# Gates and roots of a fused attention kernel: the first batch's normalisation, joined running products, and the place of the next batch's roots

## The diff under test

In the first batch the gates of all three units are normalised before most of the running products; sums of squares of units 1 and 2 are computed on VectorE alone; units 1 and 2 go through the ten steps together; their decays move in one piece. The next batch's roots of the first batch's main loop all stand in chunk 4, and in chunks 1 and 3 the scores, transposes and k copies for the following chunk (first of a unit) go behind the outputs. The second unit's `w_squares` goes behind the first `copy_k`. In later batches the roots, `norm` and `write_w` of the next batch stand one chunk later. Counts and waits follow (`cum_count`, `decays`, `squares_of`).

```diff
# sync queue
-            load_a(0, 0)
+            for u in range(UNITS):
+                load_a(0, u)
...
-            for u in range(1, UNITS):
-                load_a(0, u)
...
             load_qk(0, 1)
+            load_qk(0, 2)
+            move_decay(0, 0, 0, 1)
             store_unit(0, 0)
             load_heads(0, 0)
             load_heads(0, 1)
             load_a(1, 0)
-            move_decay(0, 0, 0, 1)
-            load_qk(0, 2)
             store_unit(0, 1)
             load_heads(0, 2)
-            move_decay(0, 1, 1, 3)
+            load_heads(0, 3)
+            move_decay(0, 2, 1, NC - 1)
+            store_unit(0, 2)
+            load_heads(0, 4)
+            load_a(1, 1)
+            load_a(1, 2)
...
# ScalarE, main loop
-                    if c + 1 < GAINS:
+                    ahead = b or c % UNIT_CHUNKS != UNIT_CHUNKS - 1
+                    if ahead and c + 1 < GAINS:
                         copy_k(b, c + 1)
...
-                    if b and more and 1 <= c <= UNITS:
-                        if c == 1:
+                    if b and more and 2 <= c <= UNITS + 1:
+                        if c == 2:
                             magnitude(b + 1, UNITS - 1)
                             exp_tables()
-                        ln(b + 1, c - 1)
-                        guess(b + 1, c - 1)
-                    if b == 0 and c == 1:
+                        ln(b + 1, c - 2)
+                        guess(b + 1, c - 2)
+                    if b == c == 0:
                         w_squares(0, 2)
                         w_ln(0, 2)
                         w_guess(0, 2)
                     if b == 0 and c == 4:
-                        magnitude(1, 2)
+                        for u in range(UNITS):
+                            magnitude(1, u)
+                        exp_tables()
+                        for u in range(2):
+                            ln(1, u)
+                            guess(1, u)
+                    if b == 0 and c == NC - 1:
+                        ln(1, 2)
+                        guess(1, 2)
                     copy_x(b, c)
+                    if not ahead and c + 1 < GAINS:
+                        copy_k(b, c + 1)
...
                     if b == 0:
+                        if c in (1, 2):
+                            squares(1, c - 1)
                         if c == 3:
                             squares(1, 2)
-                        if c == 4:
-                            exp_tables()
-                            ln(1, 2)
-                            guess(1, 2)
-                        if c in (0, 1):
-                            squares(1, c)
-                        if c == 2:
-                            for u in range(2):
-                                magnitude(1, u)
-                            exp_tables()
-                            for u in range(2):
-                                ln(1, u)
-                                guess(1, u)
...
# ScalarE, ahead of the loop
-            for u in range(1, UNITS):
-                squares(0, u)
+            nc.scalar.preload_act_table_set("sqrt_and_others")
...
+            copy_k(0, 0)
             w_squares(0, 1)
-            copy_k(0, 0)
...
# VectorE
+            def first_sumsq(u):
+                dve.wait_ge(s_a[u], 16)
+                for r in range(2):
+                    TT(m[:, r, unit(u)], araw[:, r, unit(u)], araw[:, r, unit(u)], ALU.mult).then_inc(s_sd, 1)
+                dve.wait_ge(s_sd, 2 * u)
+                TT(m[:, 0, unit(u)], m[:, 0, unit(u)], m[:, 1, unit(u)], ALU.add).then_inc(s_x2, 1)
...
                     if b == 0 and c == 2:
+                        split_w_in()
+                    if b == 0 and c == 3:
                         gate_sumsq(1, 0)
                         gate_sumsq(1, 1)
-                        split_w_in()
-                    if b == 0 and c == 3:
-                        norm(1, 0)
+                    if b == 0 and c == 4:
                         gate_sumsq(1, 2)
-                    if b == 0 and c == 4:
-                        write_w(1, 0)
...
-                        if c == 2:
+                        if c == 3:
                             norm(b + 1, 0)
-                        if c == 3:
+                        if c == 4:
                             write_w(b + 1, 0)
-                        if c == 4:
+                        if c == 5:
                             norm(b + 1, 1)
                 x_low(b, NC - 1)
-                if more and b == 0:
+                if b == 0:
+                    norm(1, 0)
+                    write_w(1, 0)
                     norm(1, 1)
...
# VectorE, first_chunks
                 mask(0, 1)
-                decay(0, 1, 1, 3)
-                cum(0, 2, 1, 0, 2)
                 state_step(0, 0)
-                cum(0, 2, 1, 2, 4)
+                w_sumsq(0, 2)
                 state_sum(0, 1)
-                cum(0, 2, 1, 4, 6)
-                mask(0, 2)
-                cum(0, 2, 1, 6, 8)
-                state_step(0, 1)
-                cum(0, 2, 1, 8, HEAD)
-                state_sum(0, 2)
-                cum(0, 2, 1, HEAD, HEAD + 1)
+                decay(0, 2, 1, NC - 1)
                 x_low(0, 0)
-                w_sumsq(0, 2)
-                decay(0, 2, 3, 5)
                 inverse(0, 2)
                 scale_qk(0, 2)
                 qk_products(0, 2, 1)
                 qk_products(0, 2, 0)
+                mask(0, 2)
+                state_step(0, 1)
+                state_sum(0, 2)
...
# VectorE, ahead of the loop
             gate_sumsq(0, 0)
+            for u in range(1, UNITS):
+                first_sumsq(u)
             norm(0, 0)
             write_w(0, 0)
-            gate_sumsq(0, 1)
-            gate_sumsq(0, 2)
-            cum(0, 0, 1, 0, HEAD + 1)
+            cum(0, 0, 1, 0, 3)
             norm(0, 1)
+            write_w(0, 1)
+            cum(0, 0, 1, 3, 5)
+            norm(0, 2)
+            write_w(0, 2)
+            cum(0, 0, 1, 5, HEAD + 1)
+            decay(0, 0, 0, 1)
+            cum(0, 1, 2, 0, 1)
             w_sumsq(0, 0)
-            write_w(0, 1)
+            cum(0, 1, 2, 1, 3)
             inverse(0, 0)
             scale_qk(0, 0)
             qk_products(0, 0, 1)
             qk_products(0, 0, 0)
-            cum(0, 1, 1, 0, HEAD + 1)
-            decay(0, 0, 0, 1)
+            cum(0, 1, 2, 3, HEAD)
             mask(0, 0)
-            norm(0, 2)
+            cum(0, 1, 2, HEAD, HEAD + 1)
+            state_sum(0, 0)
+            cum_products(0, 1, 2, HEAD + 1)
             w_sumsq(0, 1)
-            write_w(0, 2)
-            state_sum(0, 0)
+            cum_combine(0, 1, 2, HEAD + 1)
             inverse(0, 1)
...
# TensorE, main loop
-                    if c + 1 < NC:
+                    ahead = b or c % UNIT_CHUNKS != UNIT_CHUNKS - 1
+                    if ahead and c + 1 < NC:
                         scores(b, c + 1)
-                    if c + 1 < GAINS:
+                    if ahead and c + 1 < GAINS:
                         transpose_k(b, c + 1, 0)
                         transpose_k(b, c + 1, 1)
...
+                    if not ahead and c + 1 < NC:
+                        transpose_k(b, c + 1, 0)
+                        transpose_k(b, c + 1, 1)
+                        scores(b, c + 1)
+                        gain(b, c + 1)
```

More of the change, by code:

```diff
@@ L259, in program @@
         s_sq = sem("gate_squares")
+        s_sd = sem("first_gate_squares")
         s_x2 = sem("gate_sumsq")
@@ L372, in cum_count @@
             if b:
-                calls = (b - 1) * (HEAD * HEAD_OPS + UNITS * FILL_OPS) + UNITS * (HEAD * HEAD_OPS + FILL_OPS)
+                calls = b * (HEAD * HEAD_OPS + UNITS * FILL_OPS) + HEAD * HEAD_OPS
             return calls + min(k, HEAD) * HEAD_OPS + max(k - HEAD, 0) * FILL_OPS
@@ L379, in cum_done, with squares_of @@
             if b == 0:
-                return cum_count(0, u, 1, HEAD + 1)
+                return cum_count(0, 1, UNITS - 1, HEAD + u) if u else cum_count(0, 0, 1, HEAD + 1)
             return cum_count(b, 0, UNITS, HEAD + 1 + u)
         def decays(b, u):
-            return b + UNITS if b else u + 1
+            return b + 2 if b else 1 + (u > 0)
+        def squares_of(b, u):
+            return UNITS * b + u + 1 - (UNITS - 1 if b else 0)
         def cum_slices(k):
@@ L505, in _ @@
             load_a(1, 0)
-            move_decay(0, 0, 0, 1)
-            load_qk(0, 2)
             store_unit(0, 1)
             load_heads(0, 2)
-            move_decay(0, 1, 1, 3)
+            load_heads(0, 3)
[4 more added lines that the diff above has]
+            load_a(1, 2)
             def main(b):
                 more = b + 1 < B
[L514 to L520, removed]
+                if b:
+                    load_heads(b, 3)
+                    load_heads(b, 4)
                 load_heads(b, 5)
@@ L879, in gate_sumsq @@
             def gate_sumsq(b, u):
-                dve.wait_ge(s_sq, UNITS * b + u + 1)
```

(7 more changed lines are left out.)

## The computation

```python
mag = np.sqrt(a_re * a_re + a_im * a_im)
scale = np.minimum(mag, 0.999) / (mag + 1e-06)
a_re_n, a_im_n = (a_re * scale, a_im * scale)
for t in range(S):                       # S_re, S_im: 48 x 48 per head
    new_re = ar * S_re - ai * S_im       # ar, ai: gates of token t
    new_im = ar * S_im + ai * S_re
    S_re, S_im = (new_re + einsum('bhd,bhe->bhde', k[t], v[t]), new_im)
    y[t] = einsum('bhd,bhde->bhe', q[t], S_re)
...
h = np.maximum(x @ w_in, 0.0)            # x = y with heads side by side
out = (h * sigmoid(conv3(h)) @ w_out)
...
# mixture: causal softmax attention of 4 experts, the top 2 of them weighted by a gate
```

## Baseline

| | |
|---|---|
| median of 3 runs | 787.66 us (787.36 to 790.87) |
| profiled execution, its own time | 789.51 us |
| profiled span | 787.4 us |
| TensorE matmul busy | 667.9 us (85%) |
| VectorE busy | 574.5 us (73%) |
| ScalarE busy | 418.3 us (53%) |
| TensorE busy, 0 to 40 us / 40 to 140 us | 0.00 / 49.7 us |
| VectorE busy, 0 to 40 us / 40 to 140 us | 27.14 / 80.99 us |

### Profiler output for the unedited kernel

One profiled execution on the slowest core, in us unless ns is written; L12 is line 12 of the kernel. 1 busy time (PEld: TensorE's weight loads), 2 busy tenths in 40 slices (PEclk: granted clock), 3 DMA queues, 4 the chain that ended last, 5 costly groups with the idle time before them and its releaser, 6 DMA issues.

```text
span 787.4 us, 13522 instructions
## 1 busy us (share of the span) xinstructions
PE 667.9 (85%) x5424; PEld 536.1 (68%) x5424; DVE 574.5 (73%) x1131; ACT 418.3 (53%) x754; POOL 0.2 (0%) x4
## 2 busy tenths in 40 slices
PE   0025636898999998999999979999999998999998
PEld 0025525776776776776876768876976788999765
DVE  4999894799998566799998456799997366761431
ACT  7503054643576746533776664534776333654565
POOL 0000000000000000000000000000000000000000
PEclk9999756999999999999999998999999999999999
DMA  8394545510018743410029742500048350000001
GB/s 320 126 231 128 122 120 83 206 56 0 1 37 229 198 132 72 162 40 1 1 81 233 198 114 42 192 9 1 1 113 191 121 119 6 1 1 1 1 21 41
DMA packets 95838, 73.87 MB, mean 94 GB/s; under 512 B 10912, under 2 KB 87968, under 8 KB 95136
## 3 DMA queue, kind: packets, MB, share of 16 engines
q1 hardware_dynamic: 92320, 68.29, 31.9%
q10 hardware_dynamic: 3456, 4.72, 1.6%
HBM read 49.34 MB, written 23.65 MB: 93 GB/s over the span
## 4 chain that ended last, share of the span: by engine, by line
PE 57%; DVE 29%; ACT 6%; issue 5%; DMA 3%; SPq 1%; DVEq 0%; ACTq 0%
PE wide L1563 7%; PE bank L1614 5%; PE wide L1598 5%; PE wide L1544 5%; DVE cv L1093 5%; PE bank L1634 4%; PE wide L1476 4%; PE wide L1411 3%; DVE m L922 3%; PE wide L1423 3%; DVE m L921 2%; DVE heads L1098 2%; PE wide L1542 2%; DVE W L934 2%; PE wide L1486 2%
## 5 line engine op out<-in xcount | busy, mean ns | idle before, releaser
L1476 PE MATMUL wide<-x_hi_lo,win_hi 128*128 128x384 f32 x384 | 108.6, 353 | 1.6 <-DVE x_hi_lo L1055 1.0
L1169 DVE TENSOR_REDUCE nmax<-wide 128x1 f32<-128x768 f32 (+2 forms) x96 | 55.3, 617 | 51.3 <-PE wide L1572 50.8
L1411 PE MATMUL wide<-heads 96*128 96x128 f32 x384 | 56.1, 307 | 24.1 <-DMA heads<-heads_dram 24.1
L1093 DVE SCALAR_TENSOR_TENSOR cv<-h,wconv,cv 128x768 f32<-128x768 f32 x64 | 64.9, 1014 | 15.6 <-ACT cv L628 13.6
L1476 PEld LDWEIGHTS wide<-x_hi_lo,win_hi 128*128 128x128 f32 x384 | 70.7, 189 | 6.0 <-issue 3.1
L1411 PEld LDWEIGHTS wide<-heads 96*128 96x128 f32 x384 | 52.1, 217 | 28.7 <-DMA heads<-heads_dram 24.8
L1486 PE MATMUL wide<-heads,wout 128*128 128x384 f32 x192 | 66.7, 490 | 4.8 <-DVE heads L1098 4.8
L1563 PE MATMUL wide<-attn 64*128 64x512 f32 (+3 forms) x256 | 65.0, 482 | 2.3 <-ACT attn L667 2.3
L621 ACT ACTIVATE h<-wide 128x384 f32<-128x384 f32 x64 | 30.7, 492 | 67.0 <-DVE heads L1098 35.5
L1398 PE MATMUL wide<-ident,heads 96*128 96x96 f32 x160 | 19.3, 271 | 54.7 <-DMA heads<-heads_dram 54.7
L1476 PE MATMUL wide<-x_hi_lo,win_lo 128*128 128x384 f32 x192 | 65.0, 339 | 0.0
(11 more groups left out here) (161 smaller groups left out, 1430.2 us busy)
## 6 DMA issues: line engine op xcount, KB each, us to landing
heads<-heads_dram SPq DMA_DIRECT2D x96, 192.0 KB, 4.2
araw<-a_in SPq DMA_DIRECT2D x12, 768.0 KB, 6.2
araw<-qk_in SPq DMA_DIRECT2D x12, 768.0 KB, 4.9
heads_dram<-m SPq DMA_DIRECT2D x24, 384.0 KB, 3.7
heads_dram<-araw SPq DMA_DIRECT2D x24, 384.0 KB, 4.9
v<-v_in SPq DMA_DIRECT2D x4, 1536.0 KB, 8.2
out_dram<-h ACTq DMA_DIRECT2D x24, 192.0 KB, 2.2
wout<-w_out_t SPq DMA_DIRECT2D x1, 1536.0 KB, 12.1
```

Of the source, the lines that this page charges most:

```text
L1093: STT(cb, hb[:, tap:tap + S], wconv[:, mt, tap:tap + 1], cb, ALU.mult, ALU.add).then_inc(s_c, 1)
L1169: dve.tensor_reduce(nmax[:, t, side:side + 1], slot_scores(t, side), AXX, ALU.max, negate=True).then_inc(s_nm, 1)
L1411: last = MM(low[2 + quad][:, hh * P:(hh + 1) * P], k_of(c, hd), q_of(c, hd), start=True, stop=True)
L1476: last = MM(low[u % 2][:, 0:NT], w[:, k, mt * P:(mt + 1) * P], xs[:, k, n * NT:(n + 1) * NT], start=(k == 0 and part == 0), stop=(k == KT ...
```

## Forecast, written ahead of the run

VectorE was taken to set the first batch's pace and carry the chain to the end; 6.5 us net at the first tap plus 0.5 us in each of two later batches gave 780.5 us, range 773.5 to 787.

## Measured

The edit saved 1.6% of the run time.

After the change the kernel takes 776.0 us (median of 4 runs, 773.88 to 777.01) against 787.51 us (median of 4 runs, 786.57 to 790.87): a ratio of 0.9836, 95% interval 0.9803 to 0.9869. The forecast was 780.5 us with a range from 773.5 to 787; the measured time lies inside it.

The account below looks back on a forecast made before the run.

Parts of the forecast that it names:

- 6.5 us into the first batch: First batch: 11 us gained by chunk 4's scores less 4.5 given back, reaching the first convolution tap and the end.
- the later batches' price: Later batches: moving the next batch's roots by one chunk gains 0.5 us in each of two batches.
- A product of two joined units: First batch: joining units 1 and 2 makes a product take 0.55 us instead of 0.70, over twenty such products.
- unit 2's products: First batch, running q/k products: unit 2's should end near 99.5 us, 10 us earlier than 109.85.
- chunk 4 was to be scored near 113 us: First batch: unit 2's heads, loaded ahead of the next gates, scored near 113 us, 11 us earlier than 124.17.
- What is given back: First batch, from chunk 4's scores to the first convolution tap: 30 us expected instead of 25.9, counted as 4.5 lost.
- about 7 us, part of it hidden: First batch, chunk 4: two more units of three next-gate root functions on ScalarE ahead of its copies, about 0.93 us each.
- The reading of the chain: First batch up to 150.06 us: the chain runs on VectorE, with two breaks where stored heads come back from memory.
- the 4.3 us of VectorE idle time: First batch, around 84 us: VectorE's 4.3 us of idling shrink to about 2.6.
- strongest way to the other side: First batch: later heads stretch chunks 1 to 3, chunk 4 scored no earlier, crowded ScalarE queue costs 4.5 us or more: 793 us.

## Afterwards

### Why the time was forecast rightly and its reasons were not

- **The outcome.** 776.0 us from 787.51. The forecast of 780.5, faster, was on the right side and its range held, but by luck: two large errors went opposite ways. It put 6.5 us into the first batch, whose gates were to be normalised earlier and joined, and 1 us into the later batches, where the next batch's roots move one chunk later. The runs have it the other way round: with the first batch's part alone the kernel took 787.59 us beside 787.48 (ratio 0.9992, interval 0.9974 to 1.001), and with the later batches' part alone 775.95 (ratio 0.9833). The rearranged first batch, by far the larger part of the diff, was worth nothing measurable, and the later batches' few lines were worth 11.5 us.

- **The main cause.** In batches 1 and 2 of the kernel before, ScalarE's queue had the next batch's square root in chunk 1 in front of that chunk's x copy (the chunk's outputs, taken over for the MLP) and the k copy of chunk 3. Its operand, a sum on VectorE, came late: ScalarE stood 4.40 us and then worked through root, table load, logarithm, clip and exponential, and the x copy began 5.6 us after its input was ready (293.25 to 298.82 us). TensorE, which needed the k copy right behind it, stood still for 3.38 us, and its clock fell behind that. It was busy for 11.12 of the 14 us from 286 to 300, against 14.00 in the kernel after. Moved one chunk later, the roots find their operand ready and the copies go first. That the late start was the cause and not the amount of work is shown by a kernel in which the roots stayed in chunk 1 and VectorE added the squares earlier: 774.65 us, the whole gain again.

- **The step that failed: the later batches' price.** The forecast priced the move of the later batches' roots by one chunk at "0.5 us gained in each of two"; it measured 5.3 us in batch 1's chunk loop (the stretch in which the six chunks are scored and given out) and 6.9 in batch 2's. The forecast gave no row from those loops for its price. ScalarE's idle time in batch 1's chunk 1, in the trace of before, has the 4.40 us in front of a root, and the copies which TensorE needs next stand behind it.

- **Why batch 2 gave more than batch 1.** ScalarE's stall is the same 4.40 us in both, and TensorE's idle time in the chunk loop fell by the same 3.7 us (5.19 to 1.44 or 1.45). The difference is the clock behind the stall. Before, TensorE was granted 0.82 and 0.50 in the two stretches of 2.5 us from 300 to 305 us, then 1.00 again; in batch 2 it was granted 0.55, 0.50 and 0.58 in the three from 472 to 479.5. The same 540 matmuls took 34.72 us in batch 1's loop and 36.30 in batch 2's, against 33.17 and 33.18 after, at 1.00 throughout. So 1.6 of the 5.3 us and 3.1 of the 6.9 are clock. How long the lower clock lasts is not fixed by the code: with the first batch's part alone, which has the same code and the same stall in both loops, they took 40.84 and 41.36 us.

- **The first batch: the gain was there.** A product of two joined units was estimated at 0.55 us and took 0.56; unit 2's products were to end near 99.5 us and ended at 98.28; chunk 4 was to be scored near 113 us instead of 124.17, and was at 114.15. That last row moves with TensorE's clock: two other kernels with the same program up to there scored chunk 4 at 115.82 and 118.37, and TensorE was granted 0.50 from 105 to 110 us in them, 0.83 in the kernel after. The last outputs of chunk 5 ended at 131.65 to 132.97 us in four executions with the rearranged first batch, and at 141.90 to 144.60 in three with the old one: some 9 us earlier at least.

- **The first batch: the term that was mis-sized.** What is given back between the scores of chunk 4 and the first tap was put at 4.5 us (30 us instead of 25.9); it took 33.4 in the kernel after. From the end of the last outputs to the first tap it was 5.5 to 5.9 us with the old first batch and 14.1 to 15.9 with the new one: 8 to 10 us given back, all of the gain but about a microsecond. The forecast counted "about 7 us, part of it hidden" of ScalarE work as if it stood beside the outputs. It stood behind them, because the last of the three sums comes at the end of chunk 4 (129.54 us), its root waits 5.51 us for it, and all the logarithms wait in the queue behind that root. The x copies of chunks 4 and 5, which the MLP's second half needs, stood behind those, and TensorE stood still for 9.39 us. With batch 1's roots cut to 8 of 768 columns the first tap came at 139.19 us instead of 147.55 and the kernel took 768.19 us.

- **What was left of the first batch.** The first tap came at 147.09 to 147.55 us in three executions with the new order and at 147.77, 148.05 and 150.06 with the old one. The 150.06 is from the trace that the forecast was read from; TensorE was granted 0.73 and 0.58 from 140 to 145 us there, and 1.00 in the other two. In six of the seven kernels' traces batch 1's loop begins 130.3 us after the first tap. In that of the kernel after it begins 131.9 us after it, because eight matmuls at the end of the first MLP ran at a lower clock.

- **The reading of the chain.** The forecast had the chain on VectorE up to the first tap, with two breaks. From 124.17 to 150.06 us it ran on TensorE for 15.5 us, on ScalarE for 4.6 and on VectorE for about 4. That is the stretch where the gain was lost, and there ScalarE's order counted. Some sums of the forecast do not come out as written either: two units of three functions at 0.93 us are 5.6 us and not 7, 30 less 25.9 is 4.1, and the 4.3 us of VectorE idle time "around 84 us" are those of the whole stretch from 80 to 100, of which 3.4 lie between 84 and 90. None of them is large enough to change the outcome.

- **What didn't matter.** With the next gates' loads moved behind the last heads load, the first tap came at 147.09 us instead of 147.55 (a single run), while chunk 4 was scored 4 us later and chunk 5 a microsecond earlier: neither set the tap. Of the forecast's strongest way to the other side, chunk 4 scored no earlier did not come about, but the crowded ScalarE queue did, at about twice its price.

- **A table load.** The chain of waits shows 1.28 us per table load, and from the root's end (131.37 us) to the next function's start (132.68) 1.31 us in all. The Trainium skill, "ScalarE: Activation LUTs", section "What ACT_TABLE_LOAD costs", states about 1283 ns for the load, which the trace bears out, and 2.66 us in all for a switch with a drain, which it does not.

### What to carry to other kernels

A wait that stands in an engine's queue costs what is queued behind it, not what it is for: find idle time in front of an instruction that nobody needs soon, and read which needed copy comes next. Either move such an instruction behind the copy, or give it its operand earlier; here both gave the whole gain. When work is taken out of one stage, follow it to the place where it now stands: it was free only as long as its engine would have idled there.

### What was not expected of the hardware

A stall on TensorE is paid for twice when the clock falls behind it. In the kernel after TensorE stood still for 9.39 us, up to 142.80 us. It was granted 0.50, its lower level of 1.2 GHz, from 137.5 to 147.5 us, and the nine products of the second half in the MLP's first tile took 3.23 us; before, with 0.34 us of idle time in front, they took 1.82 at the full clock.

How much the second payment is differs between executions of the same code. At the end of the first batch's MLP TensorE waits 2.52 us in all seven kernels' traces. In six of them the eight products behind it took 2.85 us; in that of the kernel after they took 4.54, and the granted clock was 0.76 from 195 to 202 us. So a difference of one or two microseconds between two traces can be the clock alone, and a landmark is best compared in several executions.
